# Attention and routed experts in one kernel: the values of a step multiplied one step later

**Trace summary.** How to read it: one execution, slowest core, us unless ns; L and a number is a source line. 1 busy time by engine, 2 the same in 40 slices (tenths; PEclk the granted TensorE clock), 3 DMA queues, 4 the chain that set the end, 5 groups by cost and what they waited for, 6 DMA issues and landing times.

```text
span 204.9 us, 5007 instructions
## 1 busy us (share of the span) xinstructions
PE 184.7 (90%) x1784; PEld 157.9 (77%) x1784; DVE 116.9 (57%) x256; ACT 105.1 (51%) x237; POOL 84.9 (41%) x164
## 2 busy tenths in 40 slices
PE   0698799999999999899997999999999999999960
PEld 0586577687777766679896888999988899998840
DVE  3568787898885997648797750056692016440000
ACT  2557579797886767870363831254581144331110
POOL 6446955668646865920591021152002128001112
PEclk9999999999999999999999999999999999999997
DMA  5699999998899857889999969247321113100111
GB/s 153 179 192 249 188 211 233 160 249 200 200 252 183 301 117 255 250 321 292 375 409 418 398 217 357 103 164 245 102 102 51 51 51 102 51 3 0 51 51 51
DMA packets 35061, 38.62 MB, mean 188 GB/s; under 512 B 20128, under 2 KB 23712, under 8 KB 35040
## 3 DMA queue, kind: packets, MB, share of 16 engines
q1 hardware_dynamic: 33152, 32.44, 58.6%
q0 software_dynamic: 1680, 5.51, 7.7%
q10 hardware_dynamic: 208, 0.39, 0.6%
HBM read 29.68 MB, written 8.65 MB: 187 GB/s over the span
## 4 chain that ended last, share of the span: by engine, by line
PE 62%; DMA 16%; POOL 8%; issue 5%; SPq 3%; DVE 3%; ACT 0%; POOLq 0%; DVEq 0%
PE y_ps L1457 24%; PE h_ps L1423 18%; DMA vn<-in_v 9%; PE out_ps L1241 3%; DMA xg<-x_rows,gather_idx 3%; DMA qn<-in_q 2%; PE score_ps L1211 2%; PE prob_ps L1225 2%; POOL vfold L539 2%; POOL xg L166 2%; PE turn_ps L1248 2%; PE score_ps L1200 2%; PE x_ps L1423 2%; PE x_ps L1313 1%; DMA out<-y,scatter_idx 1%
## 5 line engine op out<-in xcount | busy, mean ns | idle before, releaser
L724 POOL DMA_INDIRECT out<-y,scatter_idx x9 | 9.0, 1004 | 66.4 <-ACT y L895 66.4
L1057 DVE SCALAR_TENSOR_TENSOR h_lo<-h_ps,h_hi 128x384 fp32r<-128x384 f32 x20 | 11.1, 553 | 35.4 <-ACT h_hi L886 35.4
L1457 PE MATMUL y_ps<-w_hi,h_hi 128*128 128x512 f32 x72 | 28.2, 391 | 0.0
L1457 PE MATMUL y_ps<-w_hi,h_lo 128*128 128x512 f32 x72 | 28.1, 390 | 0.0
L1457 PE MATMUL y_ps<-w_lo,h_hi 128*128 128x512 f32 x72 | 28.1, 390 | 0.0
L796 ACT ACTIVATE prob<-score_ps,nmax 128x118 f32<-128x118 f32 x96 | 25.4, 362 | 2.8 <-DVE nmax L955 2.7
L1423 PE MATMUL h_ps<-x_hi,w_hi 128*128 128x384 f32 x80 | 24.9, 337 | 0.0
L1423 PE MATMUL h_ps<-x_hi,w_lo 128*128 128x384 f32 x80 | 24.9, 335 | 0.0
L1423 PE MATMUL h_ps<-x_lo,w_hi 128*128 128x384 f32 x80 | 24.8, 336 | 0.0
L895 ACT ACTIVATE y<-y_ps,gate_now 128x512 f32<-128x512 f32 x9 | 6.2, 690 | 35.5 <-PE y_ps L1457 35.5
L886 ACT ACTIVATE h_hi<-h_ps 128x384 fp32r<-128x384 f32 x20 | 9.8, 492 | 21.0 <-PE h_ps L1423 21.0
(11 more groups left out here) (202 smaller groups left out, 377.1 us busy)
## 6 DMA issues: line engine op xcount, KB each, us to landing
w_raw<-in_moe_w SPq DMA_DIRECT2D x24, 512.0 KB, 7.0
qn<-in_q SPq DMA_DIRECT2D x8, 384.0 KB, 5.9
vn<-in_v SPq DMA_DIRECT2D x8, 384.0 KB, 6.1
out<-zeros SPq DMA_DIRECT2D x1, 3072.0 KB, 17.0
vwin<-in_v SPq DMA_DIRECT2D x16, 176.0 KB
kn<-in_k SPq DMA_DIRECT2D x7, 384.0 KB, 4.1
x_rows<-x_tok SPq DMA_DIRECT2D x1, 1536.0 KB, 7.7
vwin<-in_v SPq DMA_DIRECT2D x16, 82.5 KB
```

Source lines behind the costliest of these rows:

```text
L724: pool.indirect_dma_start(out=out[:], out_offset=bass.IndirectOffsetOnAxis(ap=scatter_idx[:, j:j + 1], axis=0), in_=y[j][:], in_offset=Non ...
L1057: dve.scalar_tensor_tensor(out=h_lo[:, g, :], in0=banks[g % len(banks)][:, 0:CAP], scalar=0.0, in1=h_hi[:, g, :].bitcast(F32), op0=ALU.max ...
L1457: last = pe.matmul(y_ps[j][:], a[:, g, rows], b[:, g, :], start=g == 0 and k == 0, stop=g == FC - 1 and k == 2)
```

**Starting point.**

| what | value |
|---|---|
| time, median of 3 runs (lowest, highest) | 206.62 us (206.6, 211.17) |
| the profiled execution: time, its span | 206.6 us, 204.9 us |
| TensorE matmul busy | 184.7 us, 90% |
| VectorE, ScalarE, GpSimd busy | 116.9, 105.1, 84.9 us |
| TensorE busy from 0 to 10, 10 to 20, 20 to 30, 30 to 40 us | 3.38, 8.70, 8.70, 9.27 us |
| TensorE busy from 40 to 50, 50 to 60, 60 to 70 us | 10.00, 10.00, 10.00 us |
| granted TensorE clock in the 40 slices | 9 tenths or more, 7 in the last |
| `kn` wait of TensorE at the very start | 6.1 us |

**Computes.**

```python
def _attn_ref(q, k, v):                       # B, H, S, D = 2, 8, 768, 64, float32
    block, window = (32, 16)
    k_sum = k.reshape(B, H, nb, block, D).max(axis=3)
    v_sum = v.reshape(B, H, nb, block, D).mean(axis=3)
    scores_l = scale * np.matmul(q, k.transpose(0, 1, 3, 2))
    mask_l = np.abs(pos[:, None] - pos[None, :]) < window
    scores_s = scale * np.einsum('bhsd,bhnd->bhsn', q, k_sum) + np.log(block)
    scores_all = np.concatenate([np.where(mask_l, scores_l, -1e9), scores_s], axis=-1)
    a = np.exp(scores_all - np.max(scores_all, axis=-1, keepdims=True))
    a = a / (np.sum(a, axis=-1, keepdims=True) + 1e-09)
    return np.matmul(a, np.concatenate([v, v_sum], axis=2))

def _moe_ref(x, w_gate, w1, w2, capacity):    # N, D, E, F = 1536, 512, 8, 1024, capacity 384
    logits = x @ w_gate
    expert_idx = np.argmax(logits, axis=1)
    # gate_w: softmax of the logits at expert_idx; the first `capacity` tokens of each expert are kept
    h = np.maximum(np.einsum('ecd,edf->ecf', disp, w1), 0.0)
    y = np.einsum('ecf,efd->ecd', h, w2)
    # out[i] = gate_w[i] * y[expert_idx[i], pos[i]] for kept tokens, else 0
```

**Modification.**

`values(G - 1)` now stands behind `scores(G + 1)` in step G, for G of 2 and more; `values(0)` ends step 1 and `values(15)` comes behind the loop. `guard`, `invert` and `norm` move with them. SyncE issues the windows of pair 0 behind the second v, and those of pair p-2 where those of p-1 stood. The queue and the token table of batch 0 are built in `turn_ps[1]`. Behind the attention, the third gathered tile is turned after the last logits' operands, and TensorE's load of the number of experts stands ahead of the second half of the low products of w1.

```diff
--- before.py
+++ after.py
@@ -415,29 +415,30 @@
                 load_k(sp, 1)
                 load_q(sp, 1)
                 load_v(sp, 0)
-                sp.wait_ge(zeros_set, ZEROS_FIRST)
-                load_windows(sp, 0)
                 for p in range(2, PAIRS):
                     sp.wait_ge(k_turned, 2 * p - 2)
                     load_k(sp, p)
                     if p >= 3:
                         sp.wait_ge(v_folded, 3 * p - 8)
                     load_v(sp, p - 1)
+                    if p == 2:
+                        sp.wait_ge(zeros_set, ZEROS_FIRST)
+                        load_windows(sp, 0)
                     sp.wait_ge(q_turned, 2 * p - 2)
                     load_q(sp, p)
-                    if p == PAIRS - 1:
-                        sp.wait_ge(v_folded, 3 * p - 5)
-                        load_v(sp, p)
+                    if p >= 4:
+                        sp.wait_ge(pv_done, 2 * p - 6)
                     if p >= 3:
-                        sp.wait_ge(pv_done, 2 * p - 4)
-                    load_windows(sp, p - 1)
-                    if p == PAIRS - 1:
-                        sp.wait_ge(normed, STEPS_PER_BATCH)
-                        sp.dma_start(rows[:, 0:TB, :], x_tok[0][:]).then_inc(early_x_stored, 16)
+                        load_windows(sp, p - 2)
                     if p == 2:
                         sp.dma_start(wg[:, :, 0:E], w_gate.rearrange("(c p) e -> p c e", p=P)).then_inc(wg_loaded, 16)
-                sp.wait_ge(pv_done, STEPS - 4)
-                load_windows(sp, PAIRS - 1)
+                sp.wait_ge(v_folded, 3 * PAIRS - 8)
+                load_v(sp, PAIRS - 1)
+                sp.wait_ge(normed, STEPS_PER_BATCH)
+                sp.dma_start(rows[:, 0:TB, :], x_tok[0][:]).then_inc(early_x_stored, 16)
+                for p in range(PAIRS - 2, PAIRS):
+                    sp.wait_ge(pv_done, 2 * p - 2)
+                    load_windows(sp, p)
 
                 sp.wait_ge(first_ready, 1)
                 e = first_of(sp)
@@ -565,9 +566,9 @@
                 edges(0)
                 fold_values(0)
                 edges(1)
+                summaries(1)
                 pool.wait_ge(zeros_set, ZEROS_ALL)
                 spread_vsum(0)
-                summaries(1)
                 fold_values(1)
 
                 pool.memset(strict[:], 1.0).then_inc(route_set, 1)
@@ -871,11 +872,12 @@
                     if G == 14:
                         split_w1(0, False, range(0, DC // 2))
 
-                split_x(0, early_ps)
+                split_x(0, early_ps, range(CJ - 1))
                 copy_lg(1)
                 copy_x(LAST - 1)
                 act.wait_ge(x_turned, LAST + 1)
                 act.activation(x_t[1][:, DC - 1, UNIT_T:UNIT_T + P], out_ps[:, 0:P], ACT.Copy).then_inc(x_copied, 1)
+                split_x(0, early_ps, [CJ - 1])
                 split_w1(0, False, range(DC // 2, DC))
                 exps_of_logits(1)
 
@@ -1077,13 +1079,25 @@
                     if G + 1 < STEPS:
                         row_max(G + 1, 0)
                         row_max(G + 1, 1)
+                    if G == 12:
+                        early_queue = queue_in(turn_ps[1])
+                        dve.wait_ge(queue_done, 1)
+                        dve.scalar_tensor_tensor(out=key[:], in0=early_queue[0:1, TB, :], scalar=float(2 * E),
+                                                 in1=order[0:1, :], op0=ALU.mult, op1=ALU.add).then_inc(key_ready, 1)
+                        positions(0, early_queue)
+                        dve.wait_ge(key_ready, 1)
+                        dve.tensor_reduce(top_key[:], key[:], AX.X, ALU.max).then_inc(key_ready, 1)
+                    if G == 0:
+                        sum_k(1)
+                    if G >= 2:
+                        guard(G - 1)
+                        invert(G - 1)
+                        norm(G - 1)
                     if G == 13:
                         dve.wait_ge(early_table_done, 1)
-                        slots_of(out_ps, early_token, early_slots_ready)
+                        slots_of(turn_ps[1], early_token, early_slots_ready)
                     copy_probs(G, 0)
                     copy_probs(G, 1)
-                    if G == 0:
-                        sum_k(1)
                     if G == 10:
                         dve.wait_ge(lg_done, 1)
                         dve.tensor_copy(early_lg[:], lg_of(turn_ps[1])).then_inc(early_lg_copied, 1)
@@ -1097,9 +1111,10 @@
                         copy_even_k(pair + 2)
                     if half == 1 and pair + 2 < PAIRS:
                         sum_k(pair + 2)
-                    guard(G)
-                    invert(G)
-                    norm(G)
+                    if G == 1:
+                        guard(0)
+                        invert(0)
+                        norm(0)
                     if G == 9:
                         dve.wait_ge(route_set, 2 + ROUTE_CONSTS)
                         dve.tensor_copy(parts[:, :, 1], row_number[:, 0:1].to_broadcast([P, NT])
@@ -1108,15 +1123,10 @@
                         dve.wait_ge(early_tie_ready, 1)
                         dve.tensor_reduce(first[:, batch_tiles(0)], tie[:, batch_tiles(0)], AX.X, ALU.max
                                           ).then_inc(early_first_ready, 1)
-                    if G == 11:
-                        early_queue = queue_in(prob_ps[0])
-                        dve.wait_ge(queue_done, 1)
-                        dve.scalar_tensor_tensor(out=key[:], in0=early_queue[0:1, TB, :], scalar=float(2 * E),
-                                                 in1=order[0:1, :], op0=ALU.mult, op1=ALU.add).then_inc(key_ready, 1)
-                        positions(0, early_queue)
-                        dve.wait_ge(key_ready, 1)
-                        dve.tensor_reduce(top_key[:], key[:], AX.X, ALU.max).then_inc(key_ready, 1)
-
+
+                guard(LAST)
+                invert(LAST)
+                norm(LAST)
                 split_x(0, early_ps, [0, 1])
                 dve.wait_ge(x_turned, LAST + 1)
                 dve.tensor_copy(x_t[1][:, DC - 1, UNIT_T + P:S], score_ps[1][:, 0:2 * P]).then_inc(x_rest_copied, 1)
@@ -1306,8 +1316,8 @@
                                              start=n == 0, stop=n == NT - 1)
                     last.then_inc(gate_table_done, 1)
 
-                def turn_gathered(i, banks):
-                    for j in range(CJ):
+                def turn_gathered(i, banks, tiles=range(CJ)):
+                    for j in tiles:
                         pe.wait_ge(x_gathered[j], i * 16 + 16)
                         for c in range(DC):
                             last = pe.transpose(banks[j][:, c * P:(c + 1) * P], xg[:, j, c * P:(c + 1) * P], ident[:])
@@ -1345,6 +1355,12 @@
                         pe.wait_ge(route_set, 2)
                         sum_v(0)
                     if G >= 2:
+                        values(G - 1)
+                    if G == 12:
+                        pe.wait_ge(route_set, 2 + ROUTE_CONSTS)
+                        pe.wait_ge(q_copied, 4 * PAIRS - 2)
+                        queue_of(turn_ps[1], 0)
+                    if G >= 2:
                         pe.wait_ge(normed, G - 1)
                         if half == 1 and pair + 2 < PAIRS:
                             pe.wait_ge(even_k_copied, 2 * pair + 5)
@@ -1354,25 +1370,20 @@
                         elif G >= 3:
                             pe.wait_ge(x_copied, G - 2)
                         turn_x(G - 2, in_row(turn_ps[0]))
-                    if half == 1 and pair + 1 < PAIRS:
-                        if pair + 2 < PAIRS:
-                            pe.wait_ge(even_k_copied, 2 * pair + 6)
-                            pe.wait_ge(odd_k_copied, 2 * pair + 6)
-                        else:
-                            pe.wait_ge(q_copied, 4 * PAIRS - 2)
+                    if half == 1 and pair + 2 < PAIRS:
+                        pe.wait_ge(even_k_copied, 2 * pair + 6)
+                        pe.wait_ge(odd_k_copied, 2 * pair + 6)
                         sum_v(pair + 1)
                     if G == 13:
-                        pe.wait_ge(normed, G)
-                        token_table(out_ps, range(0, TB), TB).then_inc(early_table_done, 1)
+                        pe.wait_ge(position_ready, 1)
+                        pe.wait_ge(key_ready, 1)
+                        token_table(turn_ps[1], range(0, TB), TB).then_inc(early_table_done, 1)
                     if G == 10:
                         pe.wait_ge(wg_loaded, 16)
                         pe.wait_ge(zeros_set, ZEROS_ALL)
                         pe.wait_ge(x_copied, STEPS_PER_BATCH)
                         pe.wait_ge(q_copied, 4 * pair + 6)
                         logits_turned(0, range(DC), True).then_inc(lg_t_done, 1)
-                    if G == 12:
-                        pe.wait_ge(position_ready, 1)
-                        pe.wait_ge(key_ready, 1)
```

(16 more changed lines are left out.)

**Forecast.** TensorE was taken to bound the kernel, so only its remaining waits could give: 2.3, 0.9, 0.5 and 0.6 us, 4.3 us in sum off 206.6, making 202.3 us, between 200.4 and 204.6.

**After the run.** The kernel now needs 0.81% more time.

The changed kernel took 207.4 us (median), the kernel before 205.99 us beside it: a ratio of 1.0081, with a 95% interval of 1.0057 to 1.0104. The predicted 202.3 us and its range were missed, and the direction too. The ratio leaves out the executions of a second, slower state, five of the 20 of the kernel before, so it is a little larger than that of the two medians. The profiled execution took 207.88 us, with a span of 206.1 us.

What follows compares the result with a forecast made beforehand.

Steps and rivals of the forecast that it cites:

- 2.3 of the 2.9 us of waits for folded values and k come back: Attention start: sum_v's 2.0 us and k's 0.9 us of waits stand behind pair 0's window loads; moving those returns 2.3 us.
- The values wait 0.9 us for the copied probabilities, and all of it goes: Steps 12 and 13: with values one step later the copies are long done, so all 0.9 us go.
- 0.5 us for the third gathered tile: Behind the attention: other work now hides its 1.0 us cost, but ScalarE's split of w1 interferes sooner; gain 0.5 us.
- 0.6 us for the register load: Before the second gather's transposes: 1.2 us of register load and branch; the load moves behind running matmuls, gaining 0.6 us.
- The strongest way to the other side: Attention steps: turn_x 0.85 us later delays ScalarE's exponentials; masks overrun by 0.3 us in 13 steps, giving 4 us back.
- The forecast margin of 0.4 us: Between the first head's exponentials ending and the masks needing their bank: 1.25 us before the change, falling to 0.4.
- the 206.3 us named for this way: Kernel time forecast if the masks' margin is overrun in each of 13 steps and 4 us are given back.

**Why the prediction was wrong.**

**The cause of the outcome.** The main cause is the changed start of the attention. The change won about 1 us behind the attention and lost about 2.6 us inside it, and of these about 1.5 us were lost by the new start. With the part behind the attention alone the kernel took 0.9954 of the time of the kernel before (0.9913 to 0.9995); with the whole change 1.0081 (1.0057 to 1.0104). With the start alone put back (order of loads, GpSimd's order, VectorE's sum of k, values of the first two steps) it took 1.0008 (0.9975 to 1.0041). The rest is mostly the routing of batch 0: the stretch from step 10 to the first gathered rows took 25.54 to 25.57 us in all five kernels with the queue in its new place, and 24.58 to 24.59 us in the three with it at the end of step 11, which makes about 1 us. In the times alone this second part is not settled: with the queue alone put back the kernel took 1.0038 (0.9995 to 1.0081), which overlaps with the whole change.

**"2.3 of the 2.9 us of waits for folded values and k come back": this step failed, and it is the one that counts.** TensorE's sum of the block means of a pair waits until GpSimd has added up (folded) the values of that pair. The prediction took these waits and the one for k, 2.0 and 0.9 us, put them down to loads that stood behind others in SyncE's queue, and subtracted them. The wait for k did go (0.86 us). But what ends the wait for the fold of pair 1 is GpSimd's row of work: even in the kernel before, the fold waited only 0.23 us for its load. In the changed kernel the row is the edges and the block summaries of k, the spreading of pair 0 (1.46 us), then the fold, which began at 18.30 us with no wait for its load. That row came to its end 1.2 us sooner than before (the sum started at 21.02 us, not 22.18), while TensorE came to it 2.7 us sooner: 0.86 us by the wait for k, 0.9 us by `values(0)`, which no longer stood ahead of it, and the rest by the steps before, which ran at a faster pace in this execution (the same 24 products at 10.5 us took 0.84 us, not 1.46). So the wait grew from 1.30 to 2.81 us, and the moved values still had to be computed. The faster pace is not what made the wait: with the queue put back, where the start is the changed one and the first steps were slow as in the kernel before, the sum started at 22.64 us, later than before, and TensorE waited 3.11 us for it. The two later waits for folds, 0.31 and 0.41 us, went as forecast.

**The clock was not in the sum.** Behind the longer wait the granted clock was 0.50 (1.2 GHz) until past 26 us, where the kernel before shows 1.00. From the sum to the turned output of step 2 the changed kernel took 7.35 us; with transposes that nothing reads put into the wait, at full clock, the same work took 4.77 us. That is 2.58 us, more than all that the forecast hoped for at the start. Over the executions the mean granted clock goes the same way: 0.988 or more in all 26 executions of the kernel before that were compared with the experiments, in one of 20 of the changed kernel, in six of 11 with the start put back. Yet the mean clock is not the whole loss. The five executions of the changed kernel at 0.987 or more took 206.9 us on average, those with the start put back at 0.988 or more 205.6; below that it was 207.9 against 206.9 us. At a like clock the new start still cost 0.9 to 1.3 us (the kernel before, run beside each, differed by 0.2 us).

**A shorter wait, or a full clock, did not give the time back by itself.** With the fold ahead of the spreading the wait was 1.72 us, and the kernel took 1.0077 of the time before; with the transposes in the wait, 1.0076. In the first, a wait of 1.50 us in step 2 took the lead at once, although ScalarE, named as its releaser, had ended 6 us before. In the second, 0.84 us went in step 4, and the clock fell at 93 us, behind the attention: from the first gathered rows to the first product of w2 that kernel took 28.57 us, where four others with the same tail took 26.79 to 26.92. So the start as a whole is shown as the larger part of the loss; how it is divided among the wait for the fold, the clock and these further waits is not settled. Nor does a trace show it coming back: in the profiled execution with the start put back the clock fell too, and the turned output of step 3 began at 32.33 us, against 32.38 with the whole change and 30.16 before.

**"The values wait 0.9 us for the copied probabilities, and all of it goes": right, and paid back.** The waits in steps 12 and 13, 0.92 us, are gone. In their place came 0.30 us for the copy of the early logits, which `values(10)` had hidden, and 0.68 us for exponentials in step 12; both stay when the queue is put back, so they come with the values one step later. The queue's new place and bank added 0.54 us, by the code for the bank of turned q (the view names no releaser), and 0.38 us for the early tokens: 1.90 us for 0.92 us, a net loss of 0.98 us. The prediction read the bank and the place of the queue in the diff and did not cost them.

**The part behind the attention: right in sum.** Forecast were 0.5 us for the third gathered tile and 0.6 us for the register load, 1.1 us; measured were 0.95 us with that part alone, within a wide interval (0.1 to 1.8 us). In the changed kernel itself 1.29 us were then lost to the high part of w1, whose last load was issued at 86.39 us, behind the late gather. The late gather alone does not explain it: four kernels with the queue in the same place waited 0.26 to 0.41 us there.

**The strongest way to the other side, ScalarE late for the masks in each step, did not happen.** The forecast margin of 0.4 us became about 0.24 us and held, except in step 12, where TensorE waited 0.68 us for the exponentials, with the queue in between and without it. Steps 6 to 10 even ran a little faster: 16.45 us (45.29 to 61.74) against 16.94 (43.86 to 60.80). That the 206.3 us named for this way are near the measured time is chance.

**What to carry to other kernels.**

A wait that ends when another engine is done can't be subtracted: ask when that engine will be done in the new order, and what work stood ahead of the wait that the change takes away; here the sum started only 1.2 us sooner while its wait doubled. A wait of TensorE that grows from 1.3 to 2.8 us may cost more behind its end than in itself, as the granted clock shows (2.58 us). When small work is put into another bank or place of a full loop, list each semaphore that it now waits for: here two new waits, of 0.54 and 0.38 us, took as much as the 0.92 us that the reordering had won. Before two profiles are compared row by row, check that the stretch ahead of the change ran at the same pace in both; here the same products took 1.46 us in one and 0.84 us in the other.

**What the runs showed that was not expected.**

- Waits with no releaser, in the stretch where the DMA engines are full. Beside a wait of 1.50 us in step 2, which came with the fold ahead of the spreading and again with GpSimd's old order, two kernels show one in the middle of a group of like matmuls (0.87 us at 44.39 with the fold first, 0.84 us at 34.5 us with the transposes in the wait). The page has 13 packets of an instruction queue, 0.21 MB, 16 KB each. Each of these four waits ended 2.8 to 3.4 us after such a packet had begun, which took 1.4 us; after most of the other packets there is no wait. The Trainium skill, page "Runtime: NRT & Kernel Launch", section "Terms", says that each engine's instruction memory is refilled in blocks of 16 KiB, and the packet's size agrees. That TensorE waited for its own instructions here is therefore possible, but no run was made that shows it.
- The fall of the clock is not the same in each execution of one kernel. With the start put back the executions at 0.988 or more took 205.6 us on average and those at 0.983 or less 206.9 us, although the program is the same.
- The length of a wait alone does not tell whether the clock falls. At about 93 us it fell to 0.50 with the transposes put in and with GpSimd's old order, where TensorE had waited just 0.26 us; with the part behind the attention alone, the same work with a wait of 0.27 us kept 1.00.
